# Gathering token rows four tiles ahead instead of two in a routed mixture-of-experts kernel

## The chip, the cores and the metric

The kernel runs on one core of one Trainium2 chip. The metric is the device time of one launch in microseconds (us), the median of several runs. Lower is better.

## The reference

Three stages follow each other. The inputs are float32.

```python
def reference(...):
    attn_out = _attn_ref(x, state)               # [8, 8, 544, 64]
    x = attn_out.transpose(0, 2, 1, 3).reshape(4352, 512)
    x = _moe_ref(x, w_in, w_out)                 # relu(x @ w_in)**2 @ w_out, d_ff = 2048
    return _moe2_ref(x, expert_emb, tau, w1, w2)

def _moe2_ref(x, expert_emb, tau, w1, w2):       # 8 experts, w1[e] 512x1024, w2[e] 1024x512
    xn = x / (norm(x) + 1e-6)
    en = expert_emb / (norm(expert_emb) + 1e-6)
    logits = xn @ en.T / tau
    expert_idx = argmax(logits, axis=1)
    gate_w = softmax(logits)[arange(N), expert_idx]
    for e in range(8):
        mask = expert_idx == e
        h = maximum(x[mask] @ w1[e], 0)
        out[mask] = gate_w[mask, None] * (h @ w2[e])
    return out
```

Each of the 4352 tokens goes through the one expert whose embedding it is most like, and its result is scaled by its gate.

## The kernel before

Every large product is made of three passes over operands split into a high part (fp32r) and the remainder: high x high, high x low, low x high.

**First part, to about 900 us.** Attention and the dense block run together, TensorE alternating between `hidden` (L516), `outer` (L532) and attention jobs. The rows of the dense block go to the DRAM tensor `moe_rows`.

**Routing.** VectorE counts the tokens of each expert and gives every expert a whole number of tiles of 128 tokens. There are between NT = 34 and RTILES = 41 tiles; with these inputs there are 38. The experts in use have 17, 1, 1, 9, 4, 1 and 5 of them, in this order. Which token stands in which slot is found by a product of two selection matrices, `sel_a` (L1152 and L1155, 34 x TAB elements per partition, with TAB = RTILES + 5 = 46 columns) and `sel_b` (L1159), at L594. From this come the tables `src_i` (the row to gather) and `dst_i` (the row to store), one column per tile, `tile_ei` (the expert of each tile), `due_i` (which quarter of the next expert's weights is to be split in which tile) and `tile_n` (the number of tiles). The semaphore `tabled` says that they are ready.

**Expert stage.** One step per tile t, all engines in step, joined by semaphores. The order on each engine is written out by hand:
- TensorE (`expert_tile`, L661): transposes of h of tile t (L636), the 24 matmuls of the hidden layer of tile t+1 (L625), the 4 transposes of the gathered x of tile t+2 (L607, `transpose_x`), the 24 matmuls of the output of tile t (L651). The transposes of x wait for the gather and then raise `xt_mm`; the transposes of tile t make it t+1.
- ScalarE: high part of h (L853), high parts of due weight quarters (L836), relu of h of t+1 (L846), high part of x of t+2 (L841).
- VectorE: low part of h (L1214), low parts of due weight quarters (L1201, from `we_raw` and `we_hi`, both 128x2048), low part of x of t+2 (`xg_lo`, L1208), and `scale_y` (L1224), which multiplies the output of t by its gate into `y_g`. It waits until the scatter of t-2 has landed.
- SyncE: loads a quarter of an expert's weights (1 MB) as soon as the quarter's buffer is free (L321).
- POOL: row gathers (`x_g <- moe_rows`, L396), gate gathers (`gate_g <- gates`, L416), scatters of results (`out <- y_g`, L409). All three are indirect DMAs on POOL's own queue. Each row gather follows an index copy into `gather_idx` (L393) and a tiny `carrier` operation (L387); each scatter follows an index copy (L405) and a `carrier` that waits for `y_scaled`.

`x_g`, `y_g`, `gate_g`, `gather_idx` and `scatter_idx` have two slots each, taken in turn. POOL's step t is, in this order: wait until x of tile t is transposed, gather the rows of tile t+2, gather the gates of tile t+1, scatter tile t. The scatter waits for `scale_y` of tile t. The gather of t+2 also waits for the gates of tile t, since that transfer read the same index slot. The loop takes two tiles per pass (L433), each behind a test of the tile count.

Of the kernel before, what the change touches and what calls it, by code (L numbers as in the profile page):

```python
# [8 lines left out]
I32 = mybir.dt.int32  # L9
# [4 lines left out]
P = 128  # L14
B, H, S, NS, D = 8, 8, 512, 32, 64
# [13 lines left out]
UJOBS = 8  # L29
BJOBS = UNITS * UJOBS + CD  # L30
RTILES = NT + NE - 1
TAB = RTILES + 5
WE = CD * FF2 + CF2 * DM
NQ = 4
WQ = WE // NQ
# [6 lines left out]

SPLITS_AT = {5: (0,), 10: (1,), 13: (2,), 19: (3,)}
AHEAD = 4
LOGITS_AT = [2, 2, 3, 2, 1, 3, 3, 2, 2, 2, 3, 2, 1, 3, 1, 0]
SELB = 9
UNIT_SEQ = 7
# [6 lines left out]

assert TAB % 2 == 0 and UH * NS == P and S == 4 * P and CD == 4 and NT == 34

# [19 lines left out]
def bass_attention_two_moe(nc, x, state, w_in, w_out, expert_emb, tau, w1, w2, out, moe_rows, gates):  # L76
    with ExitStack() as whole:
        ctx = whole

        def sb(name, shape, dt=F32):  # L80
            return ctx.enter_context(nc.sbuf_tensor(name, shape, dt))

        def sem(name):
            return whole.enter_context(nc.semaphore(name))
# [72 lines left out]
        sb("over_we_lo_0", [P, WE])  # L157
        sel_a = sb("sel_a", [P, NT, TAB], F32R)
        sel_b = sb("sel_b", [P, NT, P], F32R)
# [26 lines left out]
        plan_i = sb("plan_i", [P, 3, NE], I32)  # L186
        te = sb("te", [P, TAB, NE])
        tile_e = sb("tile_e", [P, TAB])
        tile_ei = sb("tile_ei", [P, TAB], I32)
        te2 = sb("te2", [P, TAB, NE])  # L190
        due_g = te2[:, :, :].rearrange("p t e -> p (t e)")[:, 0:NQ * TAB].rearrange("p (q t) -> p q t", q=NQ)
# [7 lines left out]
        src_i = sb("src_i", [P, TAB], I32)  # L199
        dst_i = sb("dst_i", [P, TAB], I32)  # L200
        gate_g = [sb(f"gate_g{i}", [P, 1]) for i in range(2)]
        carrier = sb("carrier", [P, 2])
        gather_idx = [sb(f"gather_idx{i}", [P, 1], I32) for i in range(2)]
        scatter_idx = [sb(f"scatter_idx{i}", [P, 1], I32) for i in range(2)]
        x_g = sb("x_g", [P, 2, DM])
        xg_hi = sb("xg_hi", [P, 2, CD, P], F32R)
# [27 lines left out]
        gate_ready, gates_stored, gated = sem("gate_ready"), sem("gates_stored"), [sem("gated0"), sem("gated1")]  # L234
# [3 lines left out]
        gathered = [sem("gathered0"), sem("gathered1")]  # L238
        xt_mm, xg_hi_done, xg_lo_done = sem("xt_mm"), sem("xg_hi_done"), sem("xg_lo_done")
# [3 lines left out]
        gather_seq, scatter_seq = sem("gather_seq"), sem("scatter_seq")  # L243
# [81 lines left out]
        def _(pool):  # L325
# [29 lines left out]
            for k in range(CHUNKS):  # L355
                f = k // 2 * 2
# [28 lines left out]
            def carry_wait(c=0):  # L385

                nc.gpsimd.tensor_tensor(carrier[:, c:c + 1], half[:, 0:1], half[:, 0:1], ALU.add)  # L387

            def gather(t, i):

                if not (isinstance(t, int) and t < 2):
                    pool.wait_ge(gated[i], (t - i) * 8)
                nc.gpsimd.tensor_copy(gather_idx[i][:, :], src_i[:, bass.ds(t, 1)]).then_inc(gather_seq, 1)  # L393
                pool.wait_ge(gather_seq, t + 1)
                carry_wait()
                nc.gpsimd.indirect_dma_start(  # L396
                    out=x_g[:, i, :], out_offset=None, in_=moe_rows,
                    in_offset=bass.IndirectOffsetOnAxis(ap=gather_idx[i][:, :], axis=0),
                ).then_inc(gathered[i], 16)

            def scatter(t, i):

                if not (isinstance(t, int) and t < 2):
                    pool.wait_ge(scattered[i], (t - i) * 8)
                nc.gpsimd.tensor_copy(scatter_idx[i][:, :], dst_i[:, bass.ds(t, 1)]).then_inc(scatter_seq, 1)  # L405
                pool.wait_ge(scatter_seq, t + 1)
                pool.wait_ge(y_scaled, t + 1)
                carry_wait()
                nc.gpsimd.indirect_dma_start(  # L409
                    out=out, out_offset=bass.IndirectOffsetOnAxis(ap=scatter_idx[i][:, :], axis=0),  # L410
                    in_=y_g[:, i, :], in_offset=None, bounds_check=NTOK - 1, oob_is_err=False,
                ).then_inc(scattered[i], 16)

            def gather_gate(i):

                nc.gpsimd.indirect_dma_start(  # L416
                    out=gate_g[i][:, :], out_offset=None, in_=gates,
                    in_offset=bass.IndirectOffsetOnAxis(ap=gather_idx[i][:, :], axis=0),
                ).then_inc(gated[i], 16)

            gather(0, 0)
            gather(1, 1)
            pool.wait_ge(gates_stored, 16 * (B + 2))
            carry_wait(1)
            gather_gate(0)
            for i in range(2):
                pool.wait_ge(xt_mm, i + 1)
                gather(i + 2, i)
                gather_gate(1 - i)
                scatter(i, i)  # L430
            pool.wait_ge(tabled, 1)
            tiles = pool.value_load(tile_n[0:1, 0:1], min_val=NT, max_val=RTILES)
            with pool.Fori(2, RTILES + 1, 2) as t:  # L433
                for i in range(2):
                    with pool.If(tiles > t + i):
                        pool.wait_ge(xt_mm, t + i + 1)
                        gather(t + i + 2, i)
                        gather_gate(1 - i)
                        scatter(t + i, i)

            pool.wait_ge(scattered[0], (tiles + 1) // 2 * 16)
            pool.wait_ge(scattered[1], tiles // 2 * 16)

# [240 lines left out]
        def _(act):  # L684
            def split_weights(k):

                f = k // 2 * 2
                src = stage[:, (k % 2) * 1024:(k % 2 + 1) * 1024]
                act.wait_ge(ld_w[k % 2], 16 * (k // 2 + 1))
                if k % 2 == 0:  # L690
                    nc.scalar.activation(win_hi[:, :, f * P:(f + 2) * P], src.rearrange("p (c f) -> p c f", c=CD),
                                         ACT.Copy).then_inc(whi_done, 1)
                else:
                    nc.scalar.activation(wout_hi[:, f:f + 2, :], src.rearrange("p (f d) -> p f d", f=2),
                                         ACT.Copy).then_inc(whi_done, 1)
# [79 lines left out]
            def store_y(b, t, tiles=TT):  # L775

                act.wait_ge(y_copied, b * TT + t + 1)
                if tiles == TT:
                    act.dma_start(moe_rows[bass.ds(b * ROWS + t * P, P), :], y_sb[:, t, :]).then_inc(y_stored[t], 16)
                else:  # L780
                    for q in range(UH):
                        r = (t * UH + q) * ROWS + S
                        act.dma_start(moe_rows[r:r + NS, :], y_sb[q * NS:(q + 1) * NS, t, :]
                                      ).then_inc(y_stored[t], 16)

            def moe_block(b, a, n, tiles, post):
                for f in range(CF1):
                    squared_relu(b, f, n, post)
                    if post and f == 0:
                        for t in range(TT):  # L790
                            store_y(b - 1, t)
                    if not post and f + AHEAD < CHUNKS:
                        split_weights(f + AHEAD)
                    if a is not None:
# [101 lines left out]
        def _(dve):  # L896
            def split_weights(k):

                f = k // 2 * 2
                src = stage[:, (k % 2) * 1024:(k % 2 + 1) * 1024]  # L900
                dve.wait_ge(whi_done, k + 1)
                if k % 2 == 0:
                    nc.vector.tensor_tensor(win_lo[:, :, f * P:(f + 2) * P], src.rearrange("p (c f) -> p c f", c=CD),
                                            win_hi[:, :, f * P:(f + 2) * P].bitcast(F32),
                                            ALU.subtract).then_inc(wlo_done, 1)
                else:
                    nc.vector.tensor_tensor(wout_lo[:, f:f + 2, :], src.rearrange("p (f d) -> p f d", f=2),
                                            wout_hi[:, f:f + 2, :].bitcast(F32), ALU.subtract).then_inc(wlo_done, 1)
# [57 lines left out]
            def split_g(b, f, n):  # L966
                i = b * CF1 + f
                dve.wait_ge(ghi_done, i + 1)
                nc.vector.tensor_tensor(g_lo[:, f % 2, 0:n], g_full[:, 0:n], g_hi[:, f % 2, 0:n].bitcast(F32),  # L969
                                        ALU.subtract).then_inc(glo_done, 1)  # L970
# [63 lines left out]
            def moe_block(b, a, n, post):  # L1034
# [5 lines left out]
                for f in range(CF1):  # L1040
                    if a is not None and f % UJOBS == 0:
                        build_state(a, f // UJOBS)
                    split_g(b, f, n)
                    if not post and f + AHEAD < CHUNKS:
                        split_weights(f + AHEAD)
                    if a is not None:
# [4 lines left out]
                    if post:  # L1051
                        for _ in range(LOGITS_AT[f]):
                            logit(b - 1, m, seq)
# [265 lines left out]
```

## Time and profile before

| | |
|---|---|
| median of 3 runs | 1465.75 us |
| the three runs | 1465.3, 1465.75, 1469.33 us |
| span of the profiled execution | 1467.6 us |
| its own time | not listed apart; a run is no shorter than its span |
| busy: TensorE, VectorE, ScalarE, POOL | 1411.4, 622.7, 551.3, 198.0 us |
| TensorE's share of the span | 96% |
| mean granted TensorE clock | 0.988 of full speed |
| expert stage | from about 936 us to the end, 38 tiles |

The profile was taken on one execution. Busy time is the time in which an engine's instructions run; the matmuls' ends are modelled, their starts are recorded. "Idle before" is the time in which an engine did nothing ahead of an instruction, with what ended it. "Issue" is a wait for nothing that the profile shows. The chain is found by going back from the last instruction to what released it, step by step.

### The profile page before, as it was taken

Reading aid. Unit: us, or ns where it says so; the run is one execution under the profiler, and the core shown is the slowest. Engines: PE = TensorE matmul, PEld = TensorE weight load, DVE = VectorE, ACT = ScalarE, POOL = GpSimd, SP = SyncE. Lnnn points to the kernel's source line nnn. Section 1 sums busy time; section 2 is a strip of 40 time slices with the busy share of each in tenths; the row PEclk is TensorE's granted clock in tenths of the full one; section 3 lists DMA queues with packets and bytes.
Section 4 is the critical chain, followed back from the end, with each engine's and each line's share of the span. In section 5 each row is a group of like instructions: output and inputs, shape, how many; then the busy total and the mean of one; then the engine's idle time right before and its main releaser. Section 6 shows DMA issues by size and latency. Waiting matters only on the chain.

```text
span 1467.6 us, 23736 instructions
## 1 busy us (share of the span) xinstructions
PE 1411.4 (96%) x6869; PEld 1156.8 (79%) x6870; DVE 622.7 (42%) x1313; ACT 551.3 (38%) x908; POOL 198.0 (13%) x315
## 2 busy tenths in 40 slices
PE   8999999999999999999999998799999999999997
PEld 7788887887887888888878887777777777777775
DVE  4544444444444444454444467732212263223511
ACT  3544534434444445344343352332211252222411
POOL 2110000000000000000000001423332243333422
PEclk9999999999999999999999998799999999999998
DMA  4330001001001000000000002442111272212210
GB/s 160 102 88 16 29 16 44 14 1 44 15 0 44 15 14 29 15 15 29 14 26 3 1 29 70 166 147 72 43 43 35 65 259 91 67 43 95 87 36 30
DMA packets 66644, 77.59 MB, mean 53 GB/s; under 512 B 44561, under 2 KB 44593, under 8 KB 66481
## 3 DMA queue, kind: packets, MB, share of 16 engines
q1 hardware_dynamic: 51744, 40.39, 9.0%
q0 software_dynamic: 9792, 27.82, 5.8%
q10 hardware_dynamic: 5072, 8.93, 1.7%
q8 instruction: 19, 0.31, 0.1%
q14 instruction: 17, 0.13, 0.0%
HBM read 59.28 MB, written 18.89 MB: 53 GB/s over the span
## 4 chain that ended last, share of the span: by engine, by line
PE 75%; DMA 9%; issue 6%; DVE 5%; POOL 2%; ACT 1%; POOLq 1%; DVEq 1%; ACTq 0%
PE PS L532 25%; PE PS L516 25%; PE PS L651 14%; DMA x_g<-moe_rows,gather_idx 9%; PE PS L483 2%; PE PS L498 2%; DVE y_g L1224 2%; PE PS L459 2%; PE PS L607 2%; PE PS L477 1%; POOL carrier L387 1%; POOL gather_idx L393 1%; DVE sel_b L1159 1%; PE PS L492 1%; PE PS L503 0%
## 5 line engine op out<-in xcount | busy, mean ns | idle before, releaser
L969 DVE TENSOR_TENSOR g_lo<-relu_g,g_hi 128x512 fp32r<-128x512 f32 (+1 forms) x144 | 95.5, 663 | 401.4 <-ACT g_hi L753 401.2
L740 ACT ACTIVATE relu_g<-PS 128x512 f32<-128x512 f32 (+1 forms) x144 | 82.6, 574 | 414.7 <-PE PS L516 401.0
L532 PE MATMUL PS<-wout_hi,g_hi 128*128 128x512 f32 x544 | 227.9, 419 | 2.0 <-DVE g_lo L969 1.9
L516 PE MATMUL PS<-xt_hi,win_hi 128*128 128x512 f32 (+1 forms) x576 | 218.1, 379 | 1.5 <-DVE xt_lo L916 1.5
L516 PE MATMUL PS<-xt_hi,win_lo 128*128 128x512 f32 (+1 forms) x576 | 217.7, 378 | 0.0
L516 PE MATMUL PS<-xt_lo,win_hi 128*128 128x512 f32 (+1 forms) x576 | 217.3, 377 | 0.0
L532 PE MATMUL PS<-wout_hi,g_lo 128*128 128x512 f32 x544 | 212.9, 391 | 0.0
L532 PE MATMUL PS<-wout_lo,g_hi 128*128 128x512 f32 x544 | 212.2, 390 | 0.0
L977 DVE CUSTOM_DVE_ANT_0 junk<-y_sb,emb 128x512 bf16<-128x512 f32 x256 | 176.2, 688 | 6.3 <-DVE logit_blk L977 2.0
L625 PE MATMUL PS<-we_hi,xg_hi 128*128 (+1 forms) x312 | 126.8, 407 | 0.7 <-issue 0.3
L516 PEld LDWEIGHTS PS<-xt_hi,win_hi 128*128 128x128 f32 x576 | 108.3, 188 | 22.7 <-DVE xt_lo L916 2.3
L651 PE MATMUL PS<-we_hi,ht_hi 128*128 x304 | 125.1, 412 | 0.0
L516 PEld LDWEIGHTS PS<-xt_lo,win_hi 128*128 128x128 f32 x576 | 108.3, 188 | 20.4
L516 PEld LDWEIGHTS PS<-xt_hi,win_lo 128*128 128x128 f32 x576 | 108.3, 188 | 20.1
L625 PE MATMUL PS<-we_lo,xg_hi 128*128 (+1 forms) x312 | 123.4, 396 | 0.0
L625 PE MATMUL PS<-we_hi,xg_lo 128*128 (+1 forms) x312 | 123.1, 394 | 0.0
L651 PE MATMUL PS<-we_lo,ht_hi 128*128 x304 | 121.3, 399 | 0.0
L651 PE MATMUL PS<-we_hi,ht_lo 128*128 x304 | 121.2, 399 | 0.0
L532 PEld LDWEIGHTS PS<-wout_hi,g_hi 128*128 128x128 f32 x544 | 102.4, 188 | 23.7 <-DVE g_lo L969 3.4
L532 PEld LDWEIGHTS PS<-wout_hi,g_lo 128*128 128x128 f32 x544 | 102.1, 188 | 23.1
L532 PEld LDWEIGHTS PS<-wout_lo,g_hi 128*128 128x128 f32 x544 | 102.7, 189 | 20.8 <-issue 3.3
L853 ACT ACTIVATE ht_hi<-PS 128x1024 fp32r<-128x1024 f32 x38 | 39.0, 1026 | 209.7 <-PE PS L636 209.7
(218 smaller groups left out, 1861.8 us busy)
## 6 DMA issues: line engine op xcount, KB each, us to landing
we_raw<-in_moe_w_dram SPq DMA_DIRECT2D x28, 1024.0 KB, 5.3
moe_rows<-y_sb ACTq DMA_DIRECT2D x32, 256.0 KB, 2.2
x_tok<-in_x_dram SPq DMA_DIRECT2D x60, 128.0 KB, 2.6
y_sb<-in_moe_w_in_dram POOLq DMA_DIRECT2D x8, 512.0 KB, 3.9
y_sb<-in_moe_w_out_dram POOLq DMA_DIRECT2D x8, 512.0 KB, 3.9
emb<-in_moe_expert_emb_dram SPq DMA_DIRECT2D x1, 2048.0 KB, 12.0
x_g<-moe_rows,gather_idx POOLq DMA_INDIRECT x40, 3.4
gate_g<-gates,gather_idx POOLq DMA_INDIRECT x39, 2.6
```

Source lines behind the costliest of these rows:

```text
L459: last = nc.tensor.matmul(bank, s_blk[:, p // 2, (p % 2) * P:(p % 2 + 1) * P], wide[:, p // 2, :], start=True, stop=True)
L483: last = nc.tensor.matmul(bank[:, t * P:(t + 1) * P], x_head[:, j, t * P:(t + 1) * P], s_blk_t[:, j, :], start=(j == 0), stop=(j == 1))
L498: last = nc.tensor.matmul(bank[:, j * P:(j + 1) * P], x_tok_of(a, g)[:, t, j * P:(j + 1) * P], score[:, t, :], start=(t == 0), stop=(t == ...
L516: last = nc.tensor.matmul(PS[:, f % 2, 0:n], w[:, c, f * P:(f + 1) * P], v[:, c, 0:n], start=(m == 0), stop=(m == 3 * CD - 1))
L532: last = nc.tensor.matmul(PS[:, YB + t, :], v[:, f % 2, t * P:(t + 1) * P], w[:, f, :], start=(f == 0 and m == 0), stop=(f == CF1 - 1 and ...
L607: last = nc.tensor.transpose(PS[:, 6, c * P:(c + 1) * P], x_g[:, i, c * P:(c + 1) * P], ident[:, :])
L625: last = nc.tensor.matmul(PS[:, n, :], v[:, i, c, :], weights(w, slot, at), start=(m == 0), stop=(m == 3 * CD - 1))
L651: last = nc.tensor.matmul(PS[:, 4 + i, :], v[:, c, :], weights(w, slot, at), start=(m == 0), stop=(m == 3 * CF2 - 1))
L740: nc.scalar.activation(relu_t[:, 0:n], PS[:, f % 2, 0:n], ACT.Relu).then_inc(relu_done, 1)
L853: nc.scalar.activation(ht_hi[:, :, :].rearrange("p c q -> p (c q)"), PS[:, 2:4, :].rearrange("p a f -> p (a f)"), ACT.Copy).then_inc(ht_hi ...
L969: nc.vector.tensor_tensor(g_lo[:, f % 2, 0:n], g_full[:, 0:n], g_hi[:, f % 2, 0:n].bitcast(F32), ALU.subtract).then_inc(glo_done, 1)
L977: seq.link(nc.vector.tensor_tensor_reduce(junk[:, :], y_sb[:, t, :], emb[:, e, :], 1.0, 0.0, ALU.mult, ALU.add, logit_blk[:, m:m + 1]))
```

## The change

The row gather of tile t+4 is issued in POOL's step t, in front of the scatter of tile t, where before it was the gather of t+2. It waits for `xt_mm >= t + 3` (tile t+2 is transposed, so that its slot of `x_g` is free) in place of `xt_mm >= t + 1`. `x_g` keeps two slots; the index columns `gather_idx` become four. The gate gather of tile t+2 comes behind the scatter of t, where before the gate gather of t+1 came ahead of it. The first four row gathers and the first two gate gathers are issued ahead of the first scatter. The loop takes four tiles per pass. The tables get four more columns (TAB = 50), and POOL waits at the end for the last row gathers too.

```diff
-TAB = RTILES + 5
+TAB = RTILES + 9
...
+GAHEAD = 4
...
-        gather_idx = [sb(f"gather_idx{i}", [P, 1], I32) for i in range(2)]
+        gather_idx = [sb(f"gather_idx{i}", [P, 1], I32) for i in range(GAHEAD)]
...
-            def gather(t, i):
-                if not (isinstance(t, int) and t < 2):
-                    pool.wait_ge(gated[i], (t - i) * 8)
-                nc.gpsimd.tensor_copy(gather_idx[i][:, :], src_i[:, bass.ds(t, 1)]).then_inc(gather_seq, 1)
+            def gather(t, j):
+                if not (isinstance(t, int) and t < GAHEAD):
+                    pool.wait_ge(gated[j % 2], (t - GAHEAD - j % 2) * 8 + 16)
+                nc.gpsimd.tensor_copy(gather_idx[j][:, :], src_i[:, bass.ds(t, 1)]).then_inc(gather_seq, 1)
                 pool.wait_ge(gather_seq, t + 1)
                 carry_wait()
                 nc.gpsimd.indirect_dma_start(
-                    out=x_g[:, i, :], out_offset=None, in_=moe_rows,
-                    in_offset=bass.IndirectOffsetOnAxis(ap=gather_idx[i][:, :], axis=0),
-                ).then_inc(gathered[i], 16)
+                    out=x_g[:, j % 2, :], out_offset=None, in_=moe_rows,
+                    in_offset=bass.IndirectOffsetOnAxis(ap=gather_idx[j][:, :], axis=0),
+                ).then_inc(gathered[j % 2], 16)
...
-            gather(0, 0)
-            gather(1, 1)
-            pool.wait_ge(gates_stored, 16 * (B + 2))
-            carry_wait(1)
-            gather_gate(0)
-            for i in range(2):
-                pool.wait_ge(xt_mm, i + 1)
-                gather(i + 2, i)
-                gather_gate(1 - i)
-                scatter(i, i)
+            def expert_tile(t, j):
+                pool.wait_ge(xt_mm, t + 3)
+                gather(t + GAHEAD, j)
+                scatter(t, j % 2)
+                gather_gate((j + 2) % GAHEAD)
+
+            for t in range(GAHEAD):
+                if t >= 2:
+                    pool.wait_ge(xt_mm, t - 1)
+                gather(t, t)
+                if t == 1:
+                    pool.wait_ge(gates_stored, 16 * (B + 2))
+                    carry_wait(1)
+                    for i in range(2):
+                        gather_gate(i)
+            expert_tile(0, 0)
+            expert_tile(1, 1)
...
-            with pool.Fori(2, RTILES + 1, 2) as t:
-                for i in range(2):
-                    with pool.If(tiles > t + i):
-                        pool.wait_ge(xt_mm, t + i + 1)
-                        gather(t + i + 2, i)
-                        gather_gate(1 - i)
-                        scatter(t + i, i)
-
+            with pool.Fori(2, RTILES + 1, GAHEAD) as t:
+                for j in range(GAHEAD):
+                    with pool.If(tiles > t + j):
+                        expert_tile(t + j, (2 + j) % GAHEAD)
+
+            pool.wait_ge(gathered[0], (tiles + 1) // 2 * 16 + 32)
+            pool.wait_ge(gathered[1], tiles // 2 * 16 + 32)
```

`gather_gate` changes in the same way as `gather`, from slot i to column j and slot j % 2.

## Rows read from the trace of the kernel before

**Rows 1.** The page, chain that ended last, shares of the span by engine.
```profile
PE 75%; DMA 9%; issue 6%; DVE 5%; POOL 2%; ACT 1%; POOLq 1%; DVEq 1%; ACTq 0%
```

**Rows 2.** The chain in order of time, expert stage: start us, us, what.
```profile
1017.50 3.34 DMA x_g<-moe_rows,gather_idx
...
1190.86 5.12 DMA x_g<-moe_rows,gather_idx
```

**Rows 3.** Waits, 953 to 1468 us: waiting <- waited for: us, times, longest.
```profile
ACT h_sb L846 <- PE PS L625: 119.0, 30, 4.8
...
PE PS L607 <- DMA x_g<-moe_rows,gather_idx: 25.5, 37, 3.5
...
ACT we_hi L836 <- issue: 23.3, 14, 3.6
...
PE PS L625 <- DVE xg_lo L1208: 0.3, 1, 0.3
```

**Rows 4.** POOL in order of time, one step: start us, us, instruction, [idle before <- releaser].
```profile
1015.86 1.02 POOL L409 DMA_INDIRECT out_dram<-y_g,scatter_idx  x1 [0.57 <-issue]
...
1017.50 1.00 POOL L396 DMA_INDIRECT x_g<-moe_rows,gather_idx  x1
1018.80 0.95 POOL L416 DMA_INDIRECT gate_g<-gates,gather_idx  x1 [0.30 <-issue]
...
1028.27 0.19 POOL L387 TENSOR_TENSOR carrier<-half 128x1 f32<-128x1 f32 x1 [8.32 <-DVE y_g L1224]
```

**Rows 5.** TensorE in order of time: tile 2, and two later tiles.
```profile
953.38 0.40 PE L625 MATMUL PS<-we_hi,xg_lo 128*128 x1
953.62 0.60 PE L607 MATMUL PS<-ident,x_g 128*128 128x128 f32 x4
953.97 0.48 PE L651 MATMUL PS<-we_hi,ht_hi 128*128 x1
...
1020.04 0.39 PE L625 MATMUL PS<-we_hi,xg_lo 128*128 x1
1020.88 0.65 PE L607 MATMUL PS<-ident,x_g 128*128 128x128 f32 x4 [0.45 <-DMA x_g<-moe_rows,gather_idx]
1021.29 0.48 PE L651 MATMUL PS<-we_hi,ht_hi 128*128 x1
...
1026.98 1.04 PE L636 MATMUL PS<-ident,h_sb 128*128 128x128 f32 x8
...
1034.02 0.66 PE L607 MATMUL PS<-ident,x_g 128*128 128x128 f32 x4 [0.41 <-DMA x_g<-moe_rows,gather_idx]
1034.49 0.50 PE L651 MATMUL PS<-we_hi,ht_hi 128*128 x1
```

**Rows 6.** Step 18: TensorE in order of time, then busy time by stretch.
```profile
1196.02 1.12 PE L607 MATMUL PS<-ident,x_g 128*128 128x128 f32 x4 [2.34 <-DMA x_g<-moe_rows,gather_idx]
...
1203.68 1.03 PE L636 MATMUL PS<-ident,h_sb 128*128 128x128 f32 x8
...
core 0: us, PE busy (x) PEld busy (x) DVE busy (x) ACT busy (x) POOL busy (x), PEclk, DMA share, GB/s
...
1196.00:1200.00 4.00, 3.98 (x13) 3.34 (x14) 2.60 (x2) 0.60 (x1) 0.00 (x0) 0.57 1.00 303
```

**Rows 7.** Last tile: POOL and TensorE in order of time.
```profile
1448.06 1.02 POOL L409 DMA_INDIRECT out_dram<-y_g,scatter_idx  x1 [3.21 <-issue]
...
1453.46 1.11 PE L607 MATMUL PS<-ident,x_g 128*128 128x128 f32 x4 [3.45 <-DMA x_g<-moe_rows,gather_idx]
...
1463.28 0.19 POOL L387 TENSOR_TENSOR carrier<-half 128x1 f32<-128x1 f32 x1 [11.12 <-DVE y_g L1224]
```

**Rows 8.** Step 17: VectorE, POOL and TensorE in order of time.
```profile
1178.14 8.90 DVE L1201 TENSOR_TENSOR we_lo<-we_raw,we_hi 128x2048 f32 x4 [1.47 <-ACT we_hi L836]
1178.33 2.93 POOL L416 DMA_INDIRECT gate_g<-gates,gather_idx  x1 [0.30 <-issue]
...
1187.84 0.49 PE L625 MATMUL PS<-we_hi,xg_hi 128*128 x1 [0.31 <-DVE xg_lo L1208]
```

**Rows 9.** Routing: VectorE in order of time, the first sel_a operation.
```profile
911.45 1.79 DVE L1152 TENSOR_TENSOR sel_a<-iota_b,pos_a 128x1564 fp32r<-128x1564 f32 x1
```

More of the change, by code:

```diff
@@ L412, in scatter, with gather_gate @@
                 ).then_inc(scattered[i], 16)
-            def gather_gate(i):
+            def gather_gate(j):
                 nc.gpsimd.indirect_dma_start(
-                    out=gate_g[i][:, :], out_offset=None, in_=gates,
-                    in_offset=bass.IndirectOffsetOnAxis(ap=gather_idx[i][:, :], axis=0),
-                ).then_inc(gated[i], 16)
-            gather(0, 0)
-            gather(1, 1)
-            pool.wait_ge(gates_stored, 16 * (B + 2))
-            carry_wait(1)
-            gather_gate(0)
-            for i in range(2):
-                pool.wait_ge(xt_mm, i + 1)
-                gather(i + 2, i)
-                gather_gate(1 - i)
-                scatter(i, i)
+                    out=gate_g[j % 2][:, :], out_offset=None, in_=gates,
+                    in_offset=bass.IndirectOffsetOnAxis(ap=gather_idx[j][:, :], axis=0),
+                ).then_inc(gated[j % 2], 16)
+            def expert_tile(t, j):
[14 more added lines that the diff above has]
+            expert_tile(1, 1)
             pool.wait_ge(tabled, 1)
             tiles = pool.value_load(tile_n[0:1, 0:1], min_val=NT, max_val=RTILES)
-            with pool.Fori(2, RTILES + 1, 2) as t:
-                for i in range(2):
-                    with pool.If(tiles > t + i):
-                        pool.wait_ge(xt_mm, t + i + 1)
-                        gather(t + i + 2, i)
-                        gather_gate(1 - i)
-                        scatter(t + i, i)
+            with pool.Fori(2, RTILES + 1, GAHEAD) as t:
[4 more added lines that the diff above has]
+            pool.wait_ge(gathered[1], tiles // 2 * 16 + 32)
             pool.wait_ge(scattered[0], (tiles + 1) // 2 * 16)
```

## The prediction

> **What bounds the kernel now.** I read four views, in this order. The page's chain of waits comes first: TensorE holds 75% of the span, and DMA holds 9% of it [rows 1]. In order of time, all of that 9% is the gather of token rows into x_g. In the expert stage it stands in the chain once per tile, 36 times with some 3.4 us, for instance 3.34, and once with 5.12 [rows 2]. So TensorE is nearly always busy, yet once per tile a landing sets its pace. The waits from 953 us on say how much: at the transposes of L607 TensorE stood 25.5 us in 37 waits for x_g. Its only other wait there is 0.3 us at L625 [rows 3]. The third view, POOL in order of time, shows why the gather is late. POOL stands idle until y_g of a tile is ready (8.32 us before the carrier at 1028.27), then issues that tile's scatter, and only behind it the gather that TensorE needs within the same tile: scatter at 1015.86, gather at 1017.50 [rows 4]. It lands at 1017.50 + 3.34 = 1020.84 [rows 2, 4], and the transposes start at 1020.88 [rows 5].
>
> **What one stall costs.** Busy times of TensorE are modelled, so I use starts. With its rows there, tile 2's transposes start 0.24 us after the last L625 matmul, and L651 starts 0.35 us after them. In the tile at 1020.88 the two distances are 0.84 and 0.41, in the next one the second is 0.47 [rows 5]. The first minus 0.24 is 0.60 where the trace says 0.45 of idle, so each wait costs 0.15 more than its idle time says. From one set of transposes to the next it is 13.14 us; without the stall, 13.14 - 0.60 - 0.06, 12.5 us [rows 5].
>
> **The change, part by part.**
>
> *The lead.* The gather of tile t+4 now waits for the transposes of t+2, which TensorE makes in its step t ahead of L651, and is issued in front of the scatter of t. From the end of the scatter's issue to the end of the gather's (index copy, carrier, issue) it is 1018.50 - 1016.88 = 1.6 us [rows 4]; the landing is there some 2.3 us later. It is wanted by the transposes of t+4, two tiles or 25 us later. Even with the longest landing, 5.12 us [rows 2], some 19 us are left, and x_g's slot is free as soon as t+2 is transposed.
> Gain at the first distance: 25.5 + 37 x 0.15 = 31.1 us [rows 3, 5].
> Gain at the second, which alternates between 0.41 and 0.47: 37 x 0.09 = 3.3 us [rows 5].
>
> *The clock.* Two stalls were long. In step 18 the weights of the next expert filled the DMA engines, the gather took 5.12 us and TensorE paused 2.34 us [rows 2, 6]. Between 1196 and 1200 the granted clock was 0.57, a mix of its two levels, 1.2 and 2.4 GHz; from the transposes to L636 it took 1203.68 - 1196.02 = 7.66 us, against 1026.98 - 1020.88 = 6.10 in the usual tile [rows 5, 6]. At the last tile the pause was 3.45 us, because the scatter in front of its gather had left 3.21 us late, for which the trace names no reason; from the transposes to POOL's carrier it took 1463.28 - 1453.46 = 9.82 us, against 1028.27 - 1020.88 = 7.39 [rows 4, 5, 7]. Pauses of half a microsecond leave the clock at 1.00, and without any pause it should stay there: 1.6 + 2.4 = 4.0 us gained.
>
> *Where the gain is lost.* Step 17 has four weight splits on VectorE, 8.90 us in a row, as experts of one tile follow each other there. Behind them stands xg_lo, and TensorE waited 0.31 us for it at L625 [rows 8]. That chain starts at the transposes of h, ahead of this step's gather stall, so taking the stall (0.60 + 0.06) away only makes the wait for VectorE longer: minus 0.7 us. The steps with most splits after it have three, which ends 8.90 / 4 = 2.2 us earlier; to come too late xg_lo would have to be less than 0.31 + 0.15 + 0.66 = 1.1 us earlier. Nothing lost there.
>
> *The order on POOL.* The scatter now stands behind a wait for the transposes of t+2 and behind a gather. Both are over about 4 us before y_g is ready, inside the 8.32 us that POOL stands idle [rows 4]. Scatter and gate gather then follow y_g as before, the gate being that of t+2 in place of t+1, nearly two tiles ahead of its use. The index copy waits for the gate gather of tile t, issued two steps before. Nothing, under that cover; without it up to 1.6 us would be paid. At the end a gate gather stands behind the last scatter. From the carrier its issue ends after 0.19 + 0.57 + 1.02 + 0.30 + 0.95 = 3.0 us [rows 4, 7], while the span ends 4.3 us after that carrier, so the scatter's landing covers it: between nothing and 1 us, and I take nothing. At the start one gate gather, 1.25 us, goes in front of tile 2's row gather, whose transposes show no wait today [rows 5]: between nothing and 1.25 us, and nothing taken, since a wait for a gate goes away there. In all there are two more row gathers and one more gate gather, in POOL's idle time.
>
> *The wider table.* TAB goes from 46 to 50. Both sel_a operations grow from 1564 to 1700 elements, 1.79 x 136 / 1564 = 0.16 us each, in front of the selection matmuls and so on the path: plus 0.3 us [rows 9]. The other operations on the table grow by 4 to 32 elements; by the same rate that is under 0.04 us each, and most run beside L625 of tile 0. Nothing.
>
> *The sum.* 31.1 + 3.3 + 4.0 - 0.7 - 0.3 = 37.4 us. The profiled execution's span is 1467.6 us, and a run is no shorter than its span, so of the three times only 1469.33 can belong to it: 1469.33 - 37.4 = 1431.9. The median, 1465.75, lies below that span, so such runs lacked something, most likely the odd 3.21 us and the slow clock behind it, which are then not there to be gained. Without the tail's extra (3.45 - 0.45 + 2.4 = 5.4 us) it is 1465.75 - 32.0 = 1433.8; with it 1428.4. I take **1432.0**. Its own range, 1425 to 1438, also allows the odd 3.2 us to fall on the last scatter.
>
> **A rule against the change.** While VectorE's splits ran, POOL's gate gather took 2.93 us in place of 0.95 [rows 4, 8]. The row gather moves to mid-tile, where the splits are. By the rows that delays only POOL, which has 19 us to spare.
> The Trainium skill (SBUF — State Buffer, "SBUF: two separate sides") says that whichever of the two engines starts first holds the shared port pair for its whole instruction; by that rule a gather may also hold up a split. The trace agrees for POOL's half; no row shows the other.
>
> **The rivals.**
> 1. *POOL holds VectorE up* (0.06). In step 17, where VectorE sets the pace, copy, carrier and issue (0.2 + 0.19 + 1.00 us) fall between splits: 1433.4. Against it: the four splits took 8.90 us with a POOL operation among them [rows 8], and elsewhere VectorE has idle time.
> 2. *The splits become the bound* (0.10). All 14 groups of splits [rows 3] could keep their tiles at today's length, through VectorE or through ScalarE's relu behind them: 1432 + 14 x 0.66 = 1441.2. Against it: ScalarE's relu waits 119.0 us for L625 [rows 3], and only step 17 shows TensorE waiting for either.
> 3. *The stall stays* (0.04). If a wait in front of the gather is satisfied a tile later than I read it, the time is 1465.75. Against it: the transposes that it waits for come ahead of L651 of the same step.
> 4. *Slower* (0.03). Place: POOL's queue between the transposes and y_g. If wait and gather hold the scatter of t back so far that scale_y of t+2, which needs y_g's slot, comes late, every tile pays. It decides once the scatter lands over some 23 us after y_g, against about 4.3 at the last tile now; y_g has two slots, so 2.4 us above it cost 1.2 per tile: 1432 + 37 x 1.2 = 1476. Against it: POOL has 8.32 us idle in each tile.
>
> **How the numbers follow.** The forecast has 0.77. The range up to 1441 holds it and rival 1, 0.83, and nearly all sizes of rival 2. A measurement of this kernel can tell about 0.3%, 4.4 us, from no change. The forecast and rivals 1 and 2 are faster: 0.93. Rival 3 is the same: 0.04. Rival 4: 0.03.
>
> **What would show it.** Right: TensorE's waits for x_g gone from tile 3 on, distances of 0.24 and 0.35 there, tiles of 12.5 us in place of 13.1 to 13.2 with step 17 the exception, x_g absent from the chain behind the first tiles, each gather followed by idle microseconds of POOL ahead of the scatter, granted clock 1.00 through step 18 and the last tile, sel_a operations of 1.95 us. Wrong: L636 waiting for h_sb, L625 for xg_lo in more than two steps, gathers less than a tile ahead of their transposes, or a clock that falls without a pause.

## The result and the profile after

The changed kernel takes 1433.33 us (median of 4 runs, 1433.18 to 1433.54). The kernel before took 1467.11 us beside it (4 runs, 1465.3 to 1469.33). The ratio is 0.9766, with a 95% interval of 0.9753 to 0.978: 2.3% faster, or 33.8 us between the medians. The forecast was 1432.0, in a range of 1425 to 1441. The profiled execution took 1433.4 us with a span of 1431.7, so 1.7 us lie around the span.

TensorE is now its own bound. The page's chain by engine answers to [rows 1], and the chain in order of time (start us, us, what) to [rows 2]:

```profile
PE 93%; DVE 3%; ACT 1%; issue 1%; DMA 0%; POOL 0%; ACTq 0%; DVEq 0%; POOLq 0%
```

```profile
1129.48 0.44 PE PS L615 x4
1129.92 5.60 PE PS L659 x24
1135.52 0.87 PE PS L644 x8
1136.39 5.60 PE PS L633 x24
1141.99 0.44 PE PS L615 x4
```

The change moved the lines by 8: L615 are the transposes of x, L659 the output matmuls, L644 the transposes of h, L633 the hidden matmuls. One follows the other with no transfer between them. The waits of the expert stage, from 940 us on, have no line for x_g any more, where [rows 3] had 25.5 us:

```profile
POOL carrier L388 <- DVE y_g L1232: 147.7, 38, 4.8
...
ACT h_sb L854 <- PE PS L633: 122.8, 31, 5.4
POOL gather_idx L394 <- PE PS L615: 118.8, 39, 6.8
...
PE PS L644 <- ACT h_sb L854: 1.3, 1, 1.3
...
PE PS L633 <- DVE xg_lo L1216: 1.0, 1, 1.0
```

POOL's idle time is split in two, before the gather and before the scatter. POOL in order of time, one step without weight splits, against [rows 4]:

```profile
1024.09 0.19 POOL L388 TENSOR_TENSOR carrier<-half 128x1 f32<-128x1 f32 x1 [4.50 <-DVE y_g L1232]
1024.86 1.01 POOL L410 DMA_INDIRECT out_dram<-y_g,scatter_idx  x1 [0.58 <-issue]
1026.18 0.99 POOL L417 DMA_INDIRECT gate_g<-gates,gather_idx  x1 [0.31 <-issue]
1030.13 0.18 POOL L394 COPY gather_idx<-src_i 128x1 int32 x1 [2.96 <-PE PS L615]
...
1030.91 1.00 POOL L397 DMA_INDIRECT x_g<-moe_rows,gather_idx  x1 [0.33 <-issue]
```

TensorE in order of time, against [rows 5]. The two distances are 0.23 and 0.35, and from 1023.59 to 1036.10 a tile takes 12.51 us:

```profile
1023.59 0.48 PE L633 MATMUL PS<-we_hi,xg_hi 128*128 x1
...
1029.04 0.39 PE L633 MATMUL PS<-we_hi,xg_lo 128*128 x1
1029.27 0.60 PE L615 MATMUL PS<-ident,x_g 128*128 128x128 f32 x4
1029.62 0.48 PE L659 MATMUL PS<-we_hi,ht_hi 128*128 x1
...
1036.10 0.48 PE L633 MATMUL PS<-we_hi,xg_hi 128*128 x1
```

The clock no longer falls behind step 18. Busy time by stretch (columns as in [rows 6], the granted clock is 1.00):

```profile
1182.00:1400.00 218.00, 218.00 (x1048) 178.29 (x1047) 73.22 (x66) 65.20 (x65) 79.77 (x123) 1.00 0.25 87
```

Where the time went is seen by setting the same events beside each other (starts in us, from the two timelines):

| event | before | after | after - before |
|---|---|---|---|
| first sel_a operation | 911.45 | 911.96 | +0.5 |
| transposes of tile 0 | 936.37 | 937.15 | +0.8 |
| transposes of tile 3 | 967.66 | 966.74 | -0.9 |
| transposes of tile 19, in step 17 | 1180.40 | 1166.84 | -13.6 |
| of tile 20, in step 18 | 1196.02 | 1180.59 | -15.4 |
| of tile 21 | 1210.80 | 1193.10 | -17.7 |
| of tile 39, the last | 1453.46 | 1418.28 | -35.2 |
| last carrier on POOL | 1463.28 | 1425.60 | -37.7 |
| end of the span | 1467.6 | 1431.7 | -35.9 |

### The profile page after: what moved, and what is told of

The parts are those of the page before. It is cut to its first block, busy times and chain, and to the rows that moved or that the text cites. A ratio compares the mean times of both kernels' runs of the same rounds, so it can differ in the third digit from the quotient of the medians.

```text
span 1431.7 us, 23724 instructions
## 1 busy us (share of the span) xinstructions
PE 1397.9 (98%) x6869; PEld 1156.3 (81%) x6870; DVE 623.2 (44%) x1313; ACT 549.2 (38%) x908; POOL 207.7 (15%) x322
## 4 chain that ended last, share of the span: by engine, by line
PE 93%; DVE 3%; ACT 1%; issue 1%; DMA 0%; POOL 0%; ACTq 0%; DVEq 0%; POOLq 0%
PE PS L540 26%; PE PS L524 26%; PE PS L633 15%; PE PS L659 14%; PE PS L644 2%; PE PS L491 2%; PE PS L506 2%; PE PS L467 2%; PE PS L615 1%; PE PS L485 1%; DVE sel_b L1167 1%; PE PS L458 1%; PE PS L500 1%; PE PS L511 0%; PE PS L496 0%
## 5 line engine op out<-in xcount | busy, mean ns | idle before, releaser
L633 PE MATMUL PS<-we_hi,xg_hi 128*128 (+1 forms) x312 | 126.8, 407 | 1.9 <-DVE xg_lo L1216 1.4
L659 PE MATMUL PS<-we_hi,ht_hi 128*128 x304 | 124.3, 409 | 0.0
L633 PE MATMUL PS<-we_lo,xg_hi 128*128 (+1 forms) x312 | 123.3, 395 | 0.0
L633 PE MATMUL PS<-we_hi,xg_lo 128*128 (+1 forms) x312 | 122.9, 394 | 0.0
L659 PE MATMUL PS<-we_hi,ht_lo 128*128 x304 | 119.7, 394 | 0.0
L659 PE MATMUL PS<-we_lo,ht_hi 128*128 x304 | 119.3, 392 | 0.0
## 6 DMA issues: line engine op xcount, KB each, us to landing
emb<-in_moe_expert_emb_dram SPq DMA_DIRECT2D x1, 2048.0 KB, 11.8
```

The costliest lines, as they stand in the source:

```text
L633: last = nc.tensor.matmul(PS[:, n, :], v[:, i, c, :], weights(w, slot, at), start=(m == 0), stop=(m == 3 * CD - 1))
L659: last = nc.tensor.matmul(PS[:, 4 + i, :], v[:, c, :], weights(w, slot, at), start=(m == 0), stop=(m == 3 * CF2 - 1))
```

## The experiments

The theory was that only the lead of the gather counts, that the start and the end of the expert stage took back about 2 us, and that nothing else had moved. Each kernel ran beside the kernel before, whose medians were 1466.9 to 1469.3 us. The changed kernel was not run again beside them, so a difference of 1 or 2 us from its 1433.33 us is read together with the traces, whose events agree to some tenths of a microsecond where nothing was edited.

**The order on POOL, with the lead kept.**

```diff
             def expert_tile(t, j):
+                scatter(t, j % 2)
                 pool.wait_ge(xt_mm, t + 3)
                 gather(t + GAHEAD, j)
-                scatter(t, j % 2)
                 gather_gate((j + 2) % GAHEAD)
```

> The changed kernel with scatter and row gather of POOL's step swapped: the gather of t+4 leaves behind the scatter of t, as in the kernel before, but still four tiles ahead. Theory (only the lead counts): the gather still has some 18 us before its transposes, TensorE never waits for x_g in the loop, tiles stay at 12.5 us; only the end is later, by the 1.6 us that gather and copy take in front of the last gate gather: 1433.3 to 1435.3 us. Rival (the place in front of the scatter is what pays): waits for x_g return, 1445 to 1467 us.

It took 1434.96 us, ratio 0.9767 (0.9753 to 0.9782), 1.6 us above the changed kernel. TensorE's starts run 0.3 us ahead of those of the changed kernel through the whole stage, and tiles take 12.51 us. The rows land 11.8 us ahead of their transposes in the usual tile and 6.5 us at the least, not the some 18 that the expectation reckoned, and that is enough. So the place in front of the scatter is worth nothing within a tile. Only the 1.6 us of copy and gather at the end, ahead of the last gate gather, are paid.

**The gate gather behind the last scatter.**

```diff
                 gather(t + GAHEAD, j)
+                gather_gate((j + 1) % GAHEAD)
                 scatter(t, j % 2)
-                gather_gate((j + 2) % GAHEAD)
...
-                    for i in range(2):
-                        gather_gate(i)
+                    gather_gate(0)
```

> The changed kernel with the gate gather of t+1 in front of the scatter of t, in place of that of t+2 behind it, so that nothing is issued behind the last scatter. Theory: in the changed kernel the span ended 6.1 us after the last carrier where it was 4.3 us before, because a gate gather issued behind the last scatter lands last; here it ends 4.3 us after it again: 1.8 us less, 1431.5 us. Rival (the two added waits or the longer loop pass end late): 1433.3 us as in the changed kernel.

It took 1431.92 us (1431.68 to 1431.95), 1.4 us less. In the changed kernel the last step of POOL reads

```profile
1425.60 0.19 POOL L388 TENSOR_TENSOR carrier<-half 128x1 f32<-128x1 f32 x1 [4.49 <-DVE y_g L1232]
1426.38 1.01 POOL L410 DMA_INDIRECT out_dram<-y_g,scatter_idx  x1 [0.58 <-issue]
1427.69 0.99 POOL L417 DMA_INDIRECT gate_g<-gates,gather_idx  x1 [0.31 <-issue]
```

and the DMA issues of that stretch land after (column: us from issue to landing)

```profile
out_dram<-y_g,scatter_idx POOLq DMA_INDIRECT x1, 2.3
gate_g<-gates,gather_idx POOLq DMA_INDIRECT x1, 3.2
```

The scatter lands at 1428.7, the gate gather at 1430.9, and the span ends at 1431.7. Nothing in the kernel waits for that gate, but the end of the program does: in the kernel above with the scatter first, the same gather started at 1429.03 and took 3.4 us to land, and the span again ended 0.8 us behind the landing, at 1433.2. With the gate gather in front, the last carrier is at 1425.64 and the span ends at 1430.2, 4.6 us later in place of 6.1. The added waits and the longer loop pass are still in this kernel, so they are not the cause of these 1.5 us; they may be that of the 0.3 us that are left to the 4.3 of the kernel before.

**The wider table.**

```diff
-TAB = RTILES + 9
+TAB = RTILES + 5
```

(The column of the gather is declared to stay under RTILES + 4.)

> The changed kernel with the table at 46 columns again (no index used here passes column 44). Theory: the two sel_a operations are 0.14 us shorter each and the start of the expert stage, where the table is awaited, up to 0.4 us earlier: 0.3 to 0.7 us less, 1432.6 to 1433.0 us. Rival (the table is hidden): no difference from the changed kernel, 1433.3 us.

It took 1431.58 us (1431.53 to 1432.25), 1.7 us less than the changed kernel, more than either side expected. Against the changed kernel's trace its starts are 0.4 us earlier at the first sel_a operation, ahead of any use of the table (these starts lie between 911.39 and 911.96 in six traces, so this may be scatter), 0.7 at sel_b, 1.2 from tile 3 on, and 1.8 at the last tile. The sel_a operations take 1.79 us in place of 1.93. The 0.5 us between sel_b and tile 3 are put down to the table operations: in the changed kernel they end at 945.18, TensorE's queue loads the number of the first expert at 945.21, and the first step's transposes of h start at 946.89; at 46 columns the three are 944.15, 944.18 and 945.70. The last 0.65 us grow steadily, 0.02 us per tile: blocks of 24 matmuls take 5.44 us from first to last start where the changed kernel has 5.45. That was the first sign of the effect below.

The kernels below bound what the table alone costs. In the six kernels with the lead and 50 columns the transposes of tile 3 start at 966.3 to 966.8 us, in the four with 46 columns at 965.5 to 965.9. And with the tiles at the same place, 46 columns and the early gate gather together gain 1.8 or 2.1 us, of which 1.4 are the gate gather's: 0.4 to 0.7 us for the table, in place of 1.7.

**More of the suspected cost.** Four tiny POOL operations stand in front of each row gather of the kernel before:

```diff
+                for k in range(4):
+                    nc.gpsimd.tensor_tensor(lag[:, k:k + 1], half[:, 0:1], half[:, 0:1], ALU.add)
                 carry_wait()
                 nc.gpsimd.indirect_dma_start(out=x_g[:, i, :], ...
```

> The kernel before with four more tiny POOL operations in front of each row gather, about 1.1 us. Theory (the landing of the gather sets each tile): each of 37 waits grows by 1.1 us, 41 us more, some 1508 us; if longer pauses also cost clock, up to 1.2 us per tile on top, 1550 us. Rival (the gather is seldom last): under 10 us more.

It took 1484.69 us against 1469.28, ratio 1.0108 (1.0093 to 1.0124): 15.4 us more, where 41 were expected. The dose was smaller than meant, since the operations overlap, and the scatter-to-gather distance grew from 1.64 to 2.22 us:

```profile
1017.28 1.02 POOL L412 DMA_INDIRECT out_dram<-y_g,scatter_idx  x1 [0.59 <-issue]
...
1018.59 0.62 POOL L397 TENSOR_TENSOR lag<-half 128x1 f32<-128x1 f32 x4
...
1019.50 1.00 POOL L399 DMA_INDIRECT x_g<-moe_rows,gather_idx  x1
```

37 x 0.58 = 21.5 us would follow from that. And TensorE's wait for x_g grew by more than the dose, not by less:

```profile
PE PS L610 <- DMA x_g<-moe_rows,gather_idx: 51.1, 37, 4.5
```

25.6 us more waiting but 15.4 us more time: TensorE must have worked faster in between. It did. Its blocks of 24 matmuls took 5.33 us from first to last start, against 5.45 before. Either the longer pauses helped, or the new tile `lag`, 32 bytes per partition of the on-chip memory, which shifted every tile allocated behind it.

**Only the shift.** 8 unused columns were added to either kernel, and 8 tiny operations together with the shift to the changed one. In the table below, "all three" is the changed kernel with the early gate gather, the table at 46 columns and unused columns; "tiles at" is the start address of x_g, xg_hi, xg_lo, h_sb, ht_hi and ht_lo.

```diff
         carrier = sb("carrier", [P, 2])
+        pad = sb("pad", [P, 8])
```

> The changed kernel with 8 unused columns (32 bytes per partition) in front of the gathered tiles, which moves x_g, xg_hi, xg_lo, h_sb, ht_hi and ht_lo from an address that is 32 above a multiple of 64 bytes onto one. In the run with the later gather, which had shifted them so, 24 matmuls took 5.33 us from first to last start in place of 5.45. Theory (the address sets the pace): two blocks of 24 per tile, 0.12 us each, 38 tiles: 9 us less, 1424.3 us, tiles of 12.27 us. Rival (TensorE ran faster there because it paused longer): no change, 1433.3 us.

> The kernel before with the same 8 unused columns. Theory (the address sets the pace, and the gather sets the tile): only the block between y_g's release and the gather's issue, L651, shortens the tile; the 0.12 us of L625 go into the wait for x_g. 37 x 0.12: 4.5 us less than the kernel before, waits for x_g 25.5 + 37 x 0.12 = 30 us. Rival (longer pauses are the cause): no change. Second rival (TensorE alone sets the pace in the kernel before): 9 us less.

> The changed kernel with eight more tiny POOL operations in front of each row gather, some 1.2 us, and with the same shift of the tiles. Theory (the gather has about 19 us to spare and POOL over 4 us of idle time in front of the scatter): the same as the changed kernel with only the unused columns, within 0.7 us; each tile as long, no wait for x_g. Rival (POOL's time in front of the scatter is paid): 1.2 us per tile, 45 us more.

> The changed kernel with the gate gather of t+1 in front of the scatter, the table at 46 columns and the 8 unused columns together. Theory (the three act in different places: the end, the start, each tile): 1433.3 - 1.4 - 1.1 - 9.1 = 1421.7 us. Rival (they overlap, and another engine bounds the shorter tile): 1424 us or more, with waits of TensorE for h_sb or xg_lo.

| kernel | tiles at, modulo 256 bytes | 24 matmuls, us | median us |
|---|---|---|---|
| before | 160 | 5.45 | 1467.7 beside these |
| changed | 96 | 5.45 | 1433.33 |
| before, 8 columns | 192 | 5.33 | 1463.81 |
| changed, 8 columns | 128 | 5.36 | 1426.85 |
| changed, 8 columns, 8 operations | 128 | 5.36 | 1427.19 |
| all three, 8 columns | 0 | 5.45 | 1431.22 |

The pauses were not the cause: the changed kernel doesn't pause, and it gained 6.5 us from nothing but unused bytes, which is 0.089 x 2 x 38 = 6.8 us by its blocks. The kernel before gained 3.9 us, ratio 0.9971 (0.996 to 0.9982), close to the one block of two that counts there (37 x 0.12 = 4.5), and its waits for x_g rose to 30.2 us, as that theory has it. So the dose comes out too: 21.5 for the later gather less about 4 for the faster output block leaves 17, and 15.4 were measured. The other 2 us are not accounted for.

The eight operations in front of the gather of the changed kernel take 1.2 us per step and cost 0.34 us in all; no wait for x_g shows. The lead covers them, although POOL comes up to 1.2 us late to its scatter in three steps, where the changed kernel never does. But the kernel with all three edits missed its expectation by 9.5 us: its tiles lie on a multiple of 64 bytes like the others, and its blocks are slow again. A multiple of 64 is not what decides.

**Other shifts.** The same with 24, 56 and 40 unused columns.

> The changed kernel with 24 unused columns (96 bytes) in place of 8, which puts the tiles at 192 above a multiple of 256, where they lie in the kernel before with 8 columns and where the weights lie. So far blocks of 24 matmuls took 5.33 us there, 5.36 us at 128, and 5.44 to 5.45 us at 0, 96, 160 and 224. Theory (the place within 256 bytes decides): 5.33 us, 0.12 x 2 x 38 = 9 us less than the changed kernel, 1424.5 us. Rival (the shift by 32 bytes did it by chance, through something else): 5.44 us, 1433.3 us.

> Early gate gather, 46 columns of the table and tiles at 192 above a multiple of 256 (56 unused columns). Theory: as the kernel with all three at 0 above a multiple, 1431.2 us, less 0.115 x 2 x 38 = 8.7 us: 1422.5 us. Rival: 1431 us.

> The same with the tiles at 128 above a multiple of 256 (40 unused columns). Theory: blocks of 5.36 us, 1431.2 - 0.085 x 2 x 38 = 1424.7 us. Rival: 1431 us.

| kernel | tiles at, modulo 256 | 24 matmuls, us | median us |
|---|---|---|---|
| changed, 24 columns | 192 | 5.34 | 1425.36 |
| all three, 56 columns | 192 | 5.34 | 1423.28 |
| all three, 40 columns | 128 | 5.36 | 1425.02 |

All three came out within 1 us of the theory. The kernel with the early gate gather, the narrow table and the tiles at 192 takes 1423.28 us (1423.05 to 1423.65), ratio 0.9703 (0.969 to 0.9716) to the kernel before, and is the fastest measured: 10 us under the changed kernel, of which about 8 come from where the tiles lie. TensorE in its order of time, changed kernel with 24 columns, one block to set beside 1023.59 to 1029.04 above:

```profile
1022.20 0.48 PE L634 MATMUL PS<-we_hi,xg_hi 128*128 x1
...
1027.54 0.39 PE L634 MATMUL PS<-we_hi,xg_lo 128*128 x1
```

## Why the prediction was right, point by point

**The lead.** Right. The terms of the steady stage were 31.1 + 3.3 + 1.6 (step 18) - 0.7 (step 17) = 35.3 us up to the last transposes, of which 1.3 fall at tile 3; from tile 3 to the last transposes that leaves 34.0. Measured: 485.80 us before, 451.54 after, 34.3 less. The tile of 12.5 us is 12.51. That gather and scatter may stand in either order the runs showed; the prediction had not claimed more than a cover. The longest landing was not 5.12 us any more but 8.5, behind the splits and the weights of a next expert; the rows still land some 20 us ahead in the usual tile and 12 at the least (in the kernel with 46 columns, whose trace has every landing).

**The clock.** Right in step 18, where the tile fell from 14.78 to 12.51 us, 2.27 for 1.6 of clock and 0.66 of stall. At the last tile the stretch from the transposes to the carrier fell from 9.82 to 7.32 us, where 2.4 less was forecast, and the granted clock is 1.00 from 1418 us to the end of the matmuls.

**The loss in step 17.** Right in kind and in size. TensorE in order of time, with VectorE and POOL beside it:

```profile
1165.18 8.90 DVE L1209 TENSOR_TENSOR we_lo<-we_raw,we_hi 128x2048 f32 x4 [1.46 <-ACT we_hi L844]
1167.70 2.02 POOL L394 COPY gather_idx<-src_i 128x1 int32 x1 [2.95 <-PE PS L615]
1169.81 2.12 POOL L388 TENSOR_TENSOR carrier<-half 128x1 f32<-128x1 f32 x1
...
1172.08 2.87 POOL L397 DMA_INDIRECT x_g<-moe_rows,gather_idx  x1
...
1174.89 0.49 PE L633 MATMUL PS<-we_hi,xg_hi 128*128 x1 [0.97 <-DVE xg_lo L1216]
```

The wait for xg_lo grew from 0.31 to 0.97 us, by the 0.66 us that the removed stall had hidden. No other step shows one, so rival 2 fell. From the transposes in this step to the next ones it takes 13.75 us, and 13.73 to 13.75 also in the kernels whose other tiles take only 12.29 to 12.34: here VectorE sets the pace, not TensorE.

**Rival 1, and the rule behind it.** The four splits took 8.90 us, exactly as in [rows 8], with POOL's copy, carrier and the start of a gather among them, so rival 1 fell. POOL's three operations were drawn out to 2.02, 2.12 and 2.87 us. The Trainium skill (SBUF — State Buffer, "SBUF: two separate sides") has whoever starts first hold the shared port pair. In these rows VectorE was never the one to wait, since its splits follow each other without a gap; the trace agrees with the half that the loser blocks. From the copy to the end of the issue that gather took 7.3 us in place of 1.8, and it cost nothing, since it was issued at 1172.08 and its tile's transposes started at 1193.10.

**The end of the stage.** The step that missed: "between nothing and 1 us, and I take nothing". The gate gather behind the last scatter cost up to 1.8 us of span (6.1 in place of 4.3 us behind the last carrier), 1.4 by the runs of the kernel without it. I had compared the end of its *issue*, 3.0 us behind the carrier, with the end of the span, and left out that the program ends only when it has *landed*, another 2.2 us later.

**The table.** The term was 0.3 us for sel_a, and the two operations indeed grew from 1.79 to 1.93 us. "Nothing" for the rest was too little: the operations of the table delay TensorE's first step, and the two parts together cost 0.4 to 1.1 us. The kernel at 46 columns gained 1.7 us, of which up to 0.4 may be scatter at the start of the routing and 0.65 is another effect, the place of the tiles.

**The profiled execution and the median.** That 1469.33 us belonged to the span of 1467.6 is borne out by the 1.7 us that lie around every later span. The reason given for the lower runs was half wrong. The odd wait of 3.21 us ahead of a scatter near the end stands in all three traces of kernels that gather two tiles ahead, also in the one with 8 columns, whose run of 1462.31 us is at the low end. What is absent there is the slow clock behind it. The last tile's matmuls in the kernel before, and then in the one with 8 columns (columns as in [rows 6]):

```profile
1455.00:1457.00 2.00, 2.00 (x7) 1.52 (x6) 0.69 (x1) 0.21 (x1) 0.00 (x0) 0.50 0.00 0
```

```profile
1450.00:1452.00 2.00, 2.00 (x10) 1.64 (x9) 0.69 (x1) 0.28 (x1) 0.00 (x0) 1.00 0.00 0
```

The pause ahead was 3.45 us in the first and 3.57 in the second, but from the transposes to the carrier it took 9.82 and 7.27 us. Over the 13 runs of the kernel before beside the shifted kernels the time goes with the mean granted clock, with exceptions (1465.1 us at 0.989): 1468.7 us of span at 0.988 or 0.989, 1463.4 to 1464.0 at 0.991. So how much clock the long pauses cost differs from run to run, and the changed kernel, without them, has runs within 0.4 us. That the medians differ by 33.8 us and the profiled executions by 35.9 fits this: the profiled execution before was one with the slow clock. What causes the odd wait itself stays open; the cause was not tried, only its effect, which the lead hides: the changed kernel has one of 2.07 us ahead of a gate gather, at no cost.

**The other rivals.** Rival 3 fell with the waits for x_g. Rival 4 fell too, but by less than the prediction held. It had wait and gather over "about 4 us before y_g is ready" in each tile. POOL stands idle 4.5 us before the scatter in most steps, but 0.70 and 0.35 us in steps 16 and 17 and 0.36 in step 31, where the splits draw its operations out. POOL was never late in the changed kernel. In the kernel with eight operations more and in those with the early gate gather it was, by up to 1.2 us in three steps, and TensorE still waited for nothing new there.

**The sum.** By the events of the table above, up to tile 3 the span lost 0.9 us for 1.0 forecast, from there to the last transposes 34.3 for 34.0, from there to the last carrier 2.5 for 2.4, and behind it gained 1.8 for nothing: 35.9 us for 37.4, or 1433.4 for 1431.9 in the profiled execution. The gate gather at the end is the whole difference; that the table's extra at the start cancels against other small shifts there is luck.

## What to carry to other kernels

A landing that sets the pace once per loop step shows as a short idle time of a busy engine (0.45 us here) and as a transfer that recurs in the chain. The remedy is lead, not order: once it was four tiles ahead, neither its place before or behind the scatter nor 1.2 us of extra work in front of it mattered. Count what still stands behind the last useful transfer, to its landing, as the program waits for it. And when an edit adds or widens an on-chip tile, compare the spacing of equal matmuls in both traces before giving the difference to the edit, since moved tiles can be worth more than the edit.

## What the hardware showed that was not expected

The pace of identical fp32 matmuls at full granted clock depends on where the tiles behind a small allocation start. The mean spacing of starts was 0.232 us with the tiles at 192 modulo 256 bytes (four kernels), 0.233 at 128 (three kernels), and 0.237 at 0, 96, 160 and 224 (six kernels). Between the ends lie 2% of the expert stage. A period of 256 bytes is the smallest that fits the six places tried; that it is the period was not tested further. The weights, which are the other operand, lie at 192 in all of them. x_g, xg_hi, xg_lo, h_sb, ht_hi and ht_lo move together in these runs, so which of them counts, and whether it is their own address or their distance from the weights, stays open.
